# The experts' second product from split halves of h and w2, and half of the dense weight split later

## What was changed

In the expert stage h and w2 are split as the dense part's operands are. For each slot and each half ScalarE writes the high part of w2 (`high_w2`, 1536 columns each) and VectorE the low part (`low_w2`, 1536 columns each); ScalarE makes the ReLU and high part of both halves of h (`high_h`, 512 columns each) and VectorE their low parts (`low_h`), which replace the old ReLU instructions. `down(j)` becomes three fp32r products for each of the eight K blocks, 24 instructions. The load of w2 moves ahead of that of w1 and waits for the low part of w2 two slots back instead of `down(j-2)`.

The dense weights are split in pieces of 512 columns, not 1024; each piece waits for its slot (piece n for `up(7+n)`), and only `w_in` (12 pieces) and the first half of `w_out` (6) are done in the expert stage. The second half of `w_out` is loaded by SyncE and split by ScalarE and VectorE in six pieces at f = 2 to 7 of the dense stage's first group.

```diff
-    SW = 1024
-    WS = KD * F2 // SW
+    SW = 512
+    WS = KD * F2 // SW, KD * F2 // SW // 2
+    PACE = 8
+    PARTS = ((0, 0), (0, 1), (1, 0))
...
@@ sync, experts
             fresh = rt.fresh(sp, j) if j > 1 else None
+            wait(sp, s_w2_lo, 2 * j - 2)
+            rt.load_w2(sp, w2, e, u, fresh)
             wait(sp, s_h_ps, 2 * j - 2)
             rt.load_w1(sp, w1, e, u, fresh)
-            wait(sp, s_y_ps, j - 1)
-            rt.load_w2(sp, w2, e, u, fresh)
@@ gpsimd, experts
-            for piece in range(WS):
-                n = m * WS + piece
+            for piece in range(WS[m]):
+                n = m * WS[0] + piece
+                pool.wait_ge(s_h_ps, 2 * (PACE + n))
@@ tensor, experts
         def down(j):
             wait(pe, s_ys, j)
-            pe.wait_ge(s_w2[j % 2], 16 * (j // 2 + 1))
             for k in range(K1):
                 if k % HK == 0:
                     pe.wait_ge(s_ht[k // HK], j + 1)
-                mm = pe.matmul(ps[:, 3, 0:DM], ht_sb[:, k], w2_sb[j % 2][:, k], start=(k == 0), stop=(k == K1 - 1))
+                    pe.wait_ge(s_w2_lo, 2 * j + k // HK + 1)
+                for a, b in PARTS:
+                    mm = pe.matmul(ps[:, 3, 0:DM], ht_hl[:, a, k], w2_hl[:, b, k],
+                                   start=(k == 0 and a + b == 0), stop=(k == K1 - 1 and a == 1))
+                if k == HK - 1:
+                    mm.then_inc(s_y_half, 1)
             mm.then_inc(s_y_ps, 1)
@@ scalar, experts
+        def high_w2(j, half):
+            if half == 0:
+                act.wait_ge(s_w2[j % 2], 16 * (j // 2 + 1))
+                wait(act, s_y_half, j)
+            else:
+                wait(act, s_y_ps, j)
+            ks = slice(half * HK, (half + 1) * HK)
+            act.copy(w2_hl[:, 0, ks], w2_sb[j % 2][:, ks]).then_inc(s_w2_hi, 1)
+        def high_h(j, half):
+            act.wait_ge(s_h_ps, 2 * j + half + 1)
+            act.activation(ht_hl[:, 0, half * HK:(half + 1) * HK], ps[:, 1 + half, :].rearrange("p (k t) -> p k t", k=HK),
+                           ACT.Relu).then_inc(s_ht_hi, 1)
...
         for j in range(NS):
-            act.wait_ge(s_h_ps, 2 * j + 1)
-            act.activation(ht_sb[:, 0:HK], ps[:, 1, :].rearrange("p (k t) -> p k t", k=HK), ACT.Relu)\
-               .then_inc(s_ht[0], 1)
+            high_h(j, 0)
+            high_h(j, 1)
             if j + 1 < NS:
                 take_xt(j + 1)
...
+            if j + 1 < NS:
+                high_w2(j + 1, 0)
+                high_w2(j + 1, 1)
@@ vector, experts
+        def low_w2(j, half):
+            dve.wait_ge(s_w2_hi, 2 * j + half + 1)
+            ks = slice(half * HK, (half + 1) * HK)
+            dve.tensor_tensor(w2_hl[:, 1, ks], w2_sb[j % 2][:, ks], w2_hl[:, 0, ks].bitcast(F32), ALU.subtract)\
+               .then_inc(s_w2_lo, 1)
+        def low_h(j, half):
+            dve.wait_ge(s_ht_hi, 2 * j + half + 1)
...
         for j in range(NS):
-            half(j)
+            low_h(j, 0)
+            low_h(j, 1)
...
+            if j + 1 < NS:
+                low_w2(j + 1, 0)
             keep_y(j)
+            if j + 1 < NS:
+                low_w2(j + 1, 1)
@@ tensor, mlp_down
+            if n == KL:
+                pe.wait_ge(s_late_lo, PIECES)
@@ scalar and vector, mlp, group
+                if g == 0 and FIRST <= f < FIRST + PIECES:
+                    late_high(f - FIRST)
...
+                if g == 0 and FIRST <= f < FIRST + PIECES:
+                    late_low(f - FIRST)
```

More of the change, by code:

```diff
@@ L1092, in __init__ @@
         self.win = ctx.enter_context(nc.sbuf_tensor("win", [P, 2, sh.KD, sh.F2], F32R))
-        self.wout = ctx.enter_context(nc.sbuf_tensor("wout", [P, 2, sh.F2 // P, sh.DM], F32R))
+        self.wout = ctx.enter_context(nc.sbuf_tensor("wout", [P, 2, sh.F2 // P // 2, sh.DM], F32R))
 def experts(nc, sh, cs, ctx, w1, w2, w_in, w_out, sorted_x, sorted_y, keep, rt, dense):
@@ L1105, in experts @@
     x_all, logits, ssx, cst = keep["x_all"], keep["logits"], keep["ssx"], keep["cst"]
-    assert HK * P == 512 and KD * F2 == F2 // P * DM and KD * F2 % SW == 0
+    assert HK * P == 512 and KD * F2 == F2 // P * DM and KD * F2 % (2 * SW) == 0 and PACE + sum(WS) < NS
     LAST = NT // B - 1
@@ L1116, in experts @@
     xs_t = sb("xs_t", [P, KD, P])
-    ht_sb = sb("ht_sb", [P, K1, P])
+    ht_hl = sb("ht_hl", [P, 2, K1, P], F32R)
+    w2_hl = sb("w2_hl", [P, 2, K1, DM], F32R)
     ys = sb("ys", [P, 2, DM])
@@ L1138, in experts @@
     s_h_ps = sem("s_h_ps")
+    s_ht_hi = sem("s_ht_hi")
     s_ht = [sem("s_ht_0"), sem("s_ht_1")]
+    s_w2_hi = sem("s_w2_hi")
+    s_w2_lo = sem("s_w2_lo")
+    s_y_half = sem("s_y_half")
     s_y_ps = sem("e_y_ps")
@@ L1258, in take_xt @@
             act.copy(xs_t[:, :, :], ps[:, 0, 0:DM].rearrange("p (k t) -> p k t", k=KD)).then_inc(s_xt, 1)
+        def high_w2(j, half):
[10 more added lines that the diff above has]
+                           ACT.Relu).then_inc(s_ht_hi, 1)
         take_xt(0)
+        high_w2(0, 0)
+        high_w2(0, 1)
         for j in range(NS):
-            act.wait_ge(s_h_ps, 2 * j + 1)
-            act.activation(ht_sb[:, 0:HK], ps[:, 1, :].rearrange("p (k t) -> p k t", k=HK), ACT.Relu)\
-               .then_inc(s_ht[0], 1)
+            high_h(j, 0)
+            high_h(j, 1)
             if j + 1 < NS:
@@ L1287, in _ @@
         slot = cst[:, cs.SLOT:cs.SLOT + NS2]
[L1289 to L1292, removed]
+        def low_w2(j, half):
[5 more added lines that the diff above has]
+            dve.wait_ge(s_ht_hi, 2 * j + half + 1)
+            ks = slice(half * HK, (half + 1) * HK)
+            dve.scalar_tensor_tensor(out=ht_hl[:, 1, ks], in0=ps[:, 1 + half, :].rearrange("p (k t) -> p k t", k=HK),
+                                     scalar=0.0, in1=ht_hl[:, 0, ks].bitcast(F32), op0=ALU.max, op1=ALU.subtract)\
+               .then_inc(s_ht[half], 1)
         def keep_y(j):
@@ L1389, in _ @@
             rt.lead(dve, logits, LAST, part)
+        low_w2(0, 0)
+        low_w2(0, 1)
         for j in range(NS):
-            half(j)
+            low_h(j, 0)
+            low_h(j, 1)
             if j == 0:
@@ L1405, in _, with mlp @@
                 places_back()
+            if j + 1 < NS:
+                low_w2(j + 1, 0)
             keep_y(j)
-def mlp(nc, sh, cs, ctx, sorted_y, out, keep, rt, dense):
+            if j + 1 < NS:
+                low_w2(j + 1, 1)
+def mlp(nc, sh, cs, ctx, w_out, sorted_y, out, keep, rt, dense):
     NT, KD, DM, F2, NC, B = sh.NT, sh.KD, sh.DM, sh.F2, sh.NC, sh.B
@@ L1416, in mlp @@
     place, gate, win, wout = rt.back, rt.gate, dense.win, dense.wout
-    assert GT * P == 512 and NT == GT * NC and NC % 2 == 0
+    SW = 512
+    KL = K2 // 2
+    PIECES = KL * DM // SW
+    FIRST = 2
+    assert GT * P == 512 and NT == GT * NC and NC % 2 == 0 and KL * DM % SW == 0 and FIRST + PIECES <= KL
     def sb(name, shape, dt=F32):
@@ L1431, in mlp @@
     o_sb = sb("o_sb", [P, GT, DM])
+    wout_late = sb("wout_late", [P, 2, KL, DM], F32R)
+    stage = sb("late_stage", [P, 2, SW])
     ps = ctx.enter_context(nc.psum_tensor("mlp_ps", [P, 8, 512], F32))
@@ L1447, in mlp, with piece_parts, piece_landed @@
     s_out = sem("s_out")
+    s_late = [sem("s_late_0"), sem("s_late_1")]
+    s_late_hi = sem("s_late_hi")
+    s_late_lo = sem("s_late_lo")
+    def piece_parts(i):
+        at, parts = i * SW, []
+        while at < (i + 1) * SW:
+            k, d0 = divmod(at, DM)
+            d1 = min(DM, d0 + (i + 1) * SW - at)
+            parts.append((at - i * SW, k, d0, d1))
+            at += d1 - d0
+        return parts
+    def piece_landed(i):
+        return 16 * sum(len(piece_parts(n)) for n in range(i % 2, i + 1, 2))
+    wout_cols = [wout_late[:, i].rearrange("p k d -> p (k d)") for i in range(2)]
     def each_group(body):
@@ L1465, in store @@
             sp.dma_start(dst, o_sb[:, :, :]).then_inc(s_out, 16)
+        late = w_out[KL * P:K2 * P, :].rearrange("(k p) d -> p k d", p=P)
+        sp.wait_ge(s_gather, 16 * GT)
+        for i in range(PIECES):
+            wait(sp, s_late_lo, i - 1)
+            for at, k, d0, d1 in piece_parts(i):
+                sp.dma_start(stage[:, i % 2, at:at + d1 - d0], late[:, k, d0:d1]).then_inc(s_late[i % 2], 16)
         each_group(store)
@@ L1509, in mlp_down @@
             pe.wait_ge(s_sq_lo, n + 1)
+            if n == KL:
+                pe.wait_ge(s_late_lo, PIECES)
+            rows = wout[:, :, f] if f < KL else wout_late[:, :, f - KL]
             for t in range(GT):
                 for a, b in PARTS:
-                    mm = pe.matmul(ps[:, t, 0:DM], sq_hl[:, f % RING, a, t * P:(t + 1) * P], wout[:, b, f],
+                    mm = pe.matmul(ps[:, t, 0:DM], sq_hl[:, f % RING, a, t * P:(t + 1) * P], rows[:, b],
                                    start=(f == 0 and a + b == 0), stop=(f == K2 - 1 and a == 1))
@@ L1545, in high, with late_high @@
             act.copy(sq_hl[:, f % RING, 0], sq[:, :]).then_inc(s_sq_hi, 1)
```

(10 more changed lines are left out.)

## The program it belongs to

```python
# 1. linear attention with a delta rule, batch 4, 8 heads, 768 steps, head size 48 -> x (3072 x 384)
# 2. eight experts, each token goes to one of them
logits = normalised(x) @ normalised(expert_emb).T / tau
expert_idx = argmax(logits); gate = softmax(logits)[expert_idx]
for e in range(8):
    h = maximum(x[mask] @ w1[e], 0)          # 384 -> 1024
    out[mask] = gate[mask] * (h @ w2[e])     # 1024 -> 384
# 3. one dense part over all tokens
h = maximum(x @ w_in, 0)                     # 384 -> 2048
out = (h * h) @ w_out                        # 2048 -> 384
```

## The kernel as it stood

| | |
|---|---|
| median of 3 runs | 1204.73 us (1204.06 to 1205.07) |
| the profiled execution's own time | 1206.8 us |
| its span, first to last instruction | 1205.0 us |
| TensorE busy | 1131.3 us, 94% |
| VectorE, ScalarE, GpSimd busy | 531.2, 441.4, 369.8 us |
| mean granted clock of TensorE | 0.981 of full speed |
| moved over the whole span | 130.69 MB |

### Profiler output for the unedited kernel

How to read it: one execution, slowest core, us unless ns; L and a number is a source line. 1 busy time by engine, 2 the same in 40 slices (tenths; PEclk the granted TensorE clock), 3 DMA queues, 4 the chain that set the end, 5 groups by cost and what they waited for, 6 DMA issues and landing times. The chain is left out here.

```text
span 1205.0 us, 24540 instructions
## 1 busy us (share of the span) xinstructions
PE 1131.3 (94%) x10176; PEld 971.6 (81%) x10176; DVE 531.2 (44%) x1216; ACT 441.4 (37%) x1038; POOL 369.8 (31%) x319
## 2 busy tenths in 40 slices
PE   2799999999999889999999999689999999999998
PEld 1588888888888777888778877579999999999997
DVE  4688888788887513211111111043433434343332
ACT  2477777676776511110011100033332323233332
POOL 3566667677777511133451000140010100000000
PEclk9999999999999979999999999989999999999999
DMA  6122223333330369999989640120000000000000
GB/s 109 21 41 39 37 37 68 81 81 81 74 81 16 108 251 349 377 368 375 377 284 335 224 156 27 46 79 1 27 27 27 27 1 27 1 27 1 27 1 27
DMA packets 130558, 130.69 MB, mean 108 GB/s; under 512 B 78280, under 2 KB 116880, under 8 KB 130448
## 3 DMA queue, kind: packets, MB, share of 16 engines
q1 hardware_dynamic: 120448, 105.72, 28.9%
q0 software_dynamic: 5536, 17.31, 4.1%
q10 hardware_dynamic: 4464, 6.10, 1.4%
HBM read 129.70 MB, written 21.43 MB: 125 GB/s over the span
## 5 line engine op out<-in xcount | busy, mean ns | idle before, releaser
L1501 PE MATMUL mlp_ps<-xg_t,win 128*128 128x512 f32 x864 | 216.3, 397 | 1.4 <-DVE xg_t L1574 1.4
L1512 PE MATMUL mlp_ps<-wout,sq_hl 128*128 128x384 f32 x1152 | 215.4, 336 | 0.0
L1512 PEld LDWEIGHTS mlp_ps<-wout,sq_hl 128*128 128x128 f32 x1152 | 204.2, 188 | 7.2
L1501 PEld LDWEIGHTS mlp_ps<-xg_t,win 128*128 128x128 f32 x864 | 161.5, 190 | 32.2 <-DVE xg_t L1574 1.8
L1232 PEld LDWEIGHTS expert_ps<-xs_t,w_sb 128*128 128x128 f32 x1488 | 173.5, 194 | 8.9 <-ACT xs_t L1258 1.0
L1232 PE MATMUL expert_ps<-xs_t,w_sb 128*128 128x128 f32 x1488 | 173.8, 277 | 0.6 <-ACT xs_t L1258 0.6
L1242 PE MATMUL expert_ps<-w_sb,ht_sb 128*128 128x384 f32 x496 | 165.1, 486 | 0.0
L1242 PEld LDWEIGHTS expert_ps<-w_sb,ht_sb 128*128 128x128 f32 x496 | 91.8, 190 | 57.5
L1581 DVE TENSOR_TENSOR sq<-relu 128x512 f32<-128x512 f32 x96 | 66.5, 692 | 160.9 <-ACT relu L1539 154.8
L767 DVE TENSOR_TENSOR p_cur<-newt,cst 128x256 f16<-128x256 f32 x288 | 109.0, 420 | 46.8 <-PE newt L413 43.4
L1539 ACT ACTIVATE relu<-mlp_ps 128x512 f32<-128x512 f32 x96 | 57.3, 597 | 171.9 <-PE mlp_ps L1501 171.5
(11 more groups left out here) (199 smaller groups left out, 1577.2 us busy)
## 6 DMA issues: line engine op xcount, KB each, us to landing
w_sb<-in_moe_w SPq DMA_DIRECT2D x62, 1536.0 KB
xs<-sorted_x SPq DMA_DIRECT2D x31, 192.0 KB
sorted_y<-ys ACTq DMA_DIRECT2D x31, 192.0 KB, 5.9
k_raw<-in_k SPq DMA_DIRECT2D x24, 192.0 KB, 3.0
q_pad<-in_q SPq DMA_DIRECT2D x24, 192.0 KB, 3.9
v_raw<-in_v SPq DMA_DIRECT2D x24, 192.0 KB, 4.1
out<-o_sb SPq DMA_DIRECT2D x6, 768.0 KB, 3.5
sorted_x<-zeros SPq DMA_DIRECT2D x11, 384.0 KB, 5.5
```

What stands on the lines that cost most here:

```text
L1501: mm = pe.matmul(ps[:, 4 + f % 2, :], win[:, a, kd, f * P:(f + 1) * P], xg_t[:, par, b, kd], start=(kd == 0 and a + b == 0), stop=(kd == K ...
L1512: mm = pe.matmul(ps[:, t, 0:DM], sq_hl[:, f % RING, a, t * P:(t + 1) * P], wout[:, b, f], start=(f == 0 and a + b == 0), stop=(f == K2 - 1 ...
```

## Timing with the edit

The kernel now needs 2.3% less time.

The changed kernel takes 1177.4 us in the median of four runs (1176.9 to 1178.3), the kernel before 1204.9 in the same comparison. The ratio is 0.977, with a 95% interval of 0.975 to 0.979: 27.5 us faster. The forecast was 1182 with 1174 to 1191, and "the weights are in time", the first rival, was 1176.

A forecast was written before the change was run, and what follows sets the result against it. TensorE, working in 94% of the span, was taken to bound the kernel, with DMA engines nearly full. 29.4 us less from `down`, minus 6.8 us waiting for weights, gives 22.6 us less: 1182 us against a median of 1204.73, range 1174 to 1191.

The forecast's parts named there:

- the weights are in time: Rival, expert stage: transfers are faster, so TensorE never waits for weights; 1176 us, chance 0.2.
- TensorE's part: Expert stage: `down` takes 4.22 us instead of 5.16, a slot 9.90 us, 29.4 us less over 31 slots.
- The new work hidden behind `down` and `up`: Expert stage: splitting w2 and h on ScalarE and VectorE hides behind TensorE; an 8.7 us round in a 9.9 us slot.
- the cover: Expert stage: the chain over w2's halves, 8.7 us round, is hidden by 1.2 us in a 9.9 us slot.
- The rival that the round trip becomes the bound: Expert stage: `low_w2` at GpSimd's price makes the w2 round 12.2 us; 1247 us, slower, chance 0.03.
- Slot 4: Expert stage: routing steps in slot 3 delay `low_h` of slot 4, once, 0.5 to 0.7 us.
- The DMA engines: Expert stage, slots 3 to 16: transfers have nothing to spare, so TensorE waits 6.8 us in sum for weights.
- At 364 GB/s that is 168 us: Expert stage: time to move the 61.3 MB needed before slot 16 has its weights, ending at 602 us.
- 10.1 us of full engines: Kernel before, a slot without staging: share 0.93 at 325 GB/s in 10.85 us, taken as exceeding a 9.9 us slot.
- The order of loads: Expert stage: w2(j), asked for 3.7 us into slot j-2, is needed by ScalarE in the middle of `down(j-1)`, 14 us later.
- The port: Rival, expert stage: GpSimd and VectorE hold each other up; 4.5 us in nine later slots, 1186.6 or 1190.7, chance 0.15.
- The dense stage: Six late pieces split in the dense stage's first group are ready before TensorE wants them; cost 0.

The follow-up runs named there:

- the run with that part alone: Kernel before with only the dense part changed: pieces of 512 columns tied to slots, half of `w_out` split in the dense stage; 1206.3 us, ratio 1.001.
- the two fastest kernels: The changed kernel, 1177.4 us, and the changed kernel with ScalarE's exponential of slot 3 moved behind both `high_w2`, 1174.7 us.

## Review

### Why the prediction was right and where it failed

- **TensorE's part: right.** 24 instructions at 0.1758 us were to take 4.22 and took 4.28; `turn_x` took 0.25, not 0.33; so the slot is 9.88 for 9.90, closer than its terms. The clock of `mlp_down` was said to be in the earlier trace rows, which has no window of the dense stage; it was 1.00 there too (1170 to 1200 us in the kernel before). Over 31 slots that is 30 us less, of which the two long slots give back 0.7. The span fell by 28.5: the first stage ended 1.3 us later in this execution, and the dense stage took 0.6 us less.
- **The new work hidden behind `down` and `up`: right.** `high_w2` 1.48 and `low_w2` 1.78 us; the cover is real, 1.3 us by the doubled `low_w2` for 1.2 forecast, and that run shows what is behind it, 95 us. The rival that the round trip becomes the bound had its mechanism, its sign and its price at full clock right (12.2 us a slot, 12.10 measured). "If that cover goes, every further us costs one us a slot" was too little by the clock, which fell in 17 of 31 `down`s there.
- **Slot 4: right.** 0.5 to 0.7 us expected, 0.42 measured. I had it hidden behind waits for weights; it wasn't, as there were none there.
- **The DMA engines: wrong.** The failing step is the sentence "At 364 GB/s that is 168 us". It took the rate of a stretch in which TensorE never waited for the rate that the engines can give, because their share was 1.0. The rate was what was asked for. The term was 6.8 us and measured 0 in slots 3 to 16, 0.3 us in slot 2; where the loads do set the pace the engines give 389 GB/s. The same slip is in "10.1 us of full engines" for a slot without staging: without staging the same engines moved 372 GB/s at 9.88 us a slot, and no weight was late but w1 of slot 2. My own list had the row that would have said so, 386 GB/s over 22 us, as one end of the range. The Trainium skill's figure of about 425 GB/s for a core alone (HBM Reference, Specifications (TRN2)) was nearer in its verdict (in time), though not in the figure: nothing here went above 396 in a window of 66 us or more.
- **The order of loads: right in what it enabled, not priced.** I wrote that w2 is now wanted in the middle of `down(j-1)`, and didn't work out what the old order and time of the requests would cost: 9 us.
- **The port: the mechanism right, the price 0 instead of 4.5 us.** **The dense stage: right**, 0, by the run with that part alone.

That the number came out within 5 us is no merit of the transfers' part: its wrong term was small beside the gain. With 0 in its place, and 0.5 us for slot 4, the sum is 1175.8; the median is 1177.4.

### What to carry to other kernels

A DMA share of 1 isn't a ceiling: the rate at a share near 1 was 349, 372 or 391 GB/s in the same stretch, by what was asked for. To learn the ceiling, take work out of the engine that waits, until the loads set the pace, and read the rate there. When an operand gets a preparing step on another engine, it is due where that step begins, here the middle of `down(j-1)` and no longer the start of `down(j)`, 7.8 us earlier, and its load has to be asked for earlier too: the reordered request was worth a third of the gain. And when a change makes TensorE wait, look at the granted clock before you explain the lengthened instructions by a dependency.

### What the runs showed of the hardware that was not expected

- The share of the DMA engines changes little while their rate changes by 12%: 0.99 at 349 GB/s, 1.02 at 372 (no staging), 1.04 at 391, 1.04 at 389 when the loads were the bound. With the doubled subtraction, at 305 GB/s, it was 0.85.
- TensorE's granted clock falls for a few us in a stage where it stands still about 2 us in each slot, and a `down` then takes 5.98 us instead of 4.40. By what it falls in one slot and not in the next isn't known.
- The first stage, whose code is the same everywhere, ended at different times in the profiled executions: its last product on TensorE began between 424.5 and 431.1 us after the start. That is larger than the 2.7 us between the two fastest kernels, and what makes it isn't known.
- A VectorE subtraction with both inputs in SBUF and a GpSimd conversion that reads SBUF hold each other up: GpSimd's went from 0.60 to 2.09 us, VectorE's from 1.75 to 2.36 (to 2.63 in the run with the doubled subtraction).
